# An mLSTM with a channel-mixing MLP: the attention matmuls of a chunk beside the MLP, moved into one run on TensorE

### What does this kernel compute?

```python
for t in range(S):
    m_new = np.maximum(f_gate[:, :, t] + m, i_gate[:, :, t])
    f_stab = np.exp(f_gate[:, :, t] + m - m_new)
    i_stab = np.exp(i_gate[:, :, t] - m_new)
    m = m_new
    C = f_stab[..., None, None] * C + i_stab[..., None, None] * np.einsum('bhd,bhe->bhde', vt, kt)
    n = f_stab[..., None] * n + i_stab[..., None] * kt
    h_tilde = np.einsum('bhde,bhe->bhd', C, qt)
    denom = np.maximum(np.abs(np.einsum('bhd,bhd->bh', n, qt)[..., None]), 1.0)
    y[:, :, t] = 1 / (1 + np.exp(-o_gate[:, :, t])) * h_tilde / denom
...
xt = x.transpose(0, 2, 1)                       # x: the heads of y side by side
u = x + (xt @ U @ V).transpose(0, 2, 1)
out = u + np.maximum(u @ w_ch1, 0.0) @ w_ch2
```

### Which lines change?

In `steady_chunk`, the turning back of chunk c's rows (`unturn`, `combine`) moves from the middle of chunk c to the beginning of chunk c + 1, and the scores of chunk c + 1 move from behind the update of chunk c to the front of the same chunk's run. TensorE then has in chunks 1 to 4 one run of attention matmuls without MLP matmuls between: transposes of the chunk before, scores of the next, state part, values, update. `finish` follows one chunk later, and the four parts of the decays are spread over the gaps. A chunk has five gaps in place of six (chunk 0: five as before), so that each holds a little more of the MLP. In chunk 5, the turning back of chunk 4 stands before the state part, and its `finish` just before the mixing stage.

```diff
     steps = []
     if c > 0:
+        steps += [("unturn", b, c - 1), ("combine", b, c - 1)]
+        steps += [("scores", b, c + 1)] if c < NC - 1 else []
         steps += [("inter", b, c), ("values", b, c)]
         if c < NC - 1:
             steps += [("update", b, c), ("lift", b, c), ("grow", b, c)]
             steps += [("keep", b, c + 1), ("wv", b, c + 1)] if c < NC - 2 else []
-            steps += [GAP, ("scores", b, c + 1)]
         else:
-            steps += [("lift", b, c)]
+            steps += [("lift", b, c), ("finish", b, c - 1)]
     later = at_chunk(b, c + PRING)
     exps = [on("decay", later, part) for part in range(QUARTERS)]
     if c == NC - 1:
         return steps + exps[0] + exps[1] + exps[2] + exps[3]
-    steps += [GAP, ("unturn", b, c), ("combine", b, c)] + exps[0] + exps[1]
-    steps += [GAP, ("weigh", b, c + 1, 0), ("weigh", b, c + 1, 1)] + exps[2] + exps[3] + [GAP, ("finish", b, c), GAP]
+    steps += [GAP] + exps[0] + ([("finish", b, c - 1)] if c else []) + [GAP] + exps[1]
+    steps += [GAP, ("weigh", b, c + 1, 0), ("weigh", b, c + 1, 1)] + exps[2] + [GAP] + exps[3]
     return steps + ([("fade", b, c + 2)] if c + 2 < NC else []) + [GAP]
```

### What does the profiler show before the change?

How to read it: one execution, slowest core, us unless ns; L and a number is a source line. 1 busy time by engine, 2 the same in 40 slices (tenths; PEclk the granted TensorE clock), 3 DMA queues, 4 the chain that set the end, 5 groups by cost and what they waited for, 6 DMA issues and landing times.

```text
span 386.0 us, 7611 instructions
## 1 busy us (share of the span) xinstructions
PE 359.8 (93%) x3093; PEld 326.8 (85%) x3093; DVE 185.3 (48%) x382; ACT 139.1 (36%) x353; POOL 94.6 (25%) x117
## 2 busy tenths in 40 slices
PE   7798757999999989999999989999999998999997
PEld 5677545899999968999999978999999877999996
DVE  6569965655525433635434443735443433331321
ACT  4548431844433430534343521544242101320310
POOL 4258634323413130414322140414330000000000
PEclk9859889999999999999999999999999998999999
DMA  6999995452464161443454261432110000000000
GB/s 188 263 304 309 304 231 157 137 156 82 135 197 152 64 176 58 135 121 99 140 174 153 83 186 43 137 103 77 58 37 2 17 19 17 0 19 17 19 17 34
DMA packets 23641, 44.58 MB, mean 115 GB/s; under 512 B 3048, under 2 KB 12888, under 8 KB 23608
## 3 DMA queue, kind: packets, MB, share of 16 engines
q1 hardware_dynamic: 23608, 44.11, 38.1%
HBM read 40.01 MB, written 4.09 MB: 114 GB/s over the span
## 4 chain that ended last, share of the span: by engine, by line
issue 40%; PE 38%; POOL 15%; DVE 2%; ACT 1%; DMA 1%; SPq 0%; POOLq 0%; DVEq 0%
PE ps_mlp L924 5%; PE ps_mlp L926 5%; PE ps_mlp L925 5%; PE ps_mlp L905 4%; POOL g_max L580 4%; PE ps_mlp L906 4%; PE ps_mlp L907 4%; POOL faded L613 3%; POOL kept_sb L603 3%; PE ps_scores L790 3%; POOL wv L598 2%; POOL y_sb L619 2%; PE ps_mlp L911 2%; PE ps_mlp L910 2%; PE ps_y L802 1%
## 5 line engine op out<-in xcount | busy, mean ns | idle before, releaser
L1125 DVE SCALAR_TENSOR_TENSOR h_lo<-ps_mlp,h_hi 128x384 fp32r<-128x384 f32 x80 | 44.4, 556 | 68.7 <-ACT h_hi L689 68.7
L924 PE MATMUL ps_mlp<-w_down_hi,h_hi 128*128 128x320 f32 x240 | 76.2, 317 | 0.4 <-DVE ut_lo L1120 0.4
L925 PE MATMUL ps_mlp<-w_down_lo,h_hi 128*128 128x320 f32 x240 | 73.9, 308 | 0.0
L926 PE MATMUL ps_mlp<-w_down_hi,h_lo 128*128 128x320 f32 x240 | 73.8, 308 | 0.0
L689 ACT ACTIVATE h_hi<-ps_mlp 128x384 fp32r<-128x384 f32 x80 | 39.1, 489 | 85.0 <-PE ps_mlp L911 85.0
L905 PE MATMUL ps_mlp<-ut_hi,w_up_hi 128*128 128x384 f32 x160 | 57.7, 361 | 0.8 <-DVE u_rows L1114 0.6
L907 PE MATMUL ps_mlp<-ut_hi,w_up_lo 128*128 128x384 f32 x160 | 54.4, 340 | 0.0
L906 PE MATMUL ps_mlp<-ut_lo,w_up_hi 128*128 128x384 f32 x160 | 54.4, 340 | 0.0
L619 POOL TENSOR_TENSOR y_sb<-y_sb,den 128x320 f32<-128x320 f32 x24 | 17.3, 722 | 120.7 <-DVE den L1092 120.7
L924 PEld LDWEIGHTS ps_mlp<-w_down_hi,h_hi 128*128 128x128 f32 x240 | 45.0, 188 | 1.7 <-DVE ut_lo L1120 0.6
L683 ACT ACTIVATE probs<-g_max,gate_cols 128x128 f32<-128x128 f32 x144 | 45.3, 391 | 0.1
(11 more groups left out here) (90 smaller groups left out, 509.0 us busy)
## 6 DMA issues: line engine op xcount, KB each, us to landing
qk<-qk_heads SPq DMA_DIRECT2D x24, 448.0 KB, 4.3
g_max<-gate_rows SPq DMA_DIRECT2D x18, 512.0 KB, 3.9
kv<-kv_rows SPq DMA_DIRECT2D x24, 324.0 KB, 4.7
o_sb<-o_rows SPq DMA_DIRECT2D x8, 480.0 KB, 4.3
out<-out_sb SPq DMA_DIRECT2D x24, 160.0 KB, 1.8
faded<-state_decays SPq DMA_DIRECT2D x40, 80.0 KB
scratch<-w_down SPq DMA_DIRECT2D x5, 320.0 KB, 7.9
g_max<-w_up SPq DMA_DIRECT2D x4, 320.0 KB, 6.7
```

The source lines that it names most:

```text
L924: pe.matmul(o, h_hi[:, m, ts], w_down_hi[:, m], start=(m == 0), stop=False)
L925: pe.matmul(o, h_hi[:, m, ts], w_down_lo[:, m], start=False, stop=False)
L926: last = pe.matmul(o, h_lo[:, m, ts], w_down_hi[:, m], start=False, stop=(m == NM - 1))
L1125: dve.scalar_tensor_tensor(out=h_lo[:, m], in0=bank(use, BT), scalar=0.0, in1=h_hi[:, m].bitcast(F32), op0=ALU.max, op1=ALU.subtract).then ...
```

### How fast was the old version?

| what | before |
|---|---|
| median of 3 runs | 386.88 us |
| profiled execution, its own time | 387.7 us |
| its span | 386.0 us |
| PE (TensorE matmul) busy | 359.8 us, 93% |
| DVE (VectorE) busy | 185.3 us, 48% |
| ACT (ScalarE) busy | 139.1 us, 36% |
| POOL (GpSimd) busy | 94.6 us, 25% |
| mean granted TensorE clock | 0.969 |

### Faster or slower?

The edit cost 1.7% of the run time.

The changed kernel takes 394.69 us (median of 6 runs, 393.59 to 398.38) against 387.79 us (median of 6 runs): a ratio of 1.0167, 95% interval 1.0114 to 1.022. It is slower by about 6.5 us by this ratio (the medians differ by 6.9 us); 389.5 us (385.8 to 393.0) had been forecast, against a kernel before of 386.88 us.

What follows compares the result with a forecast made beforehand. The prediction took TensorE, busy for 93% of the span, to bound the kernel in these chunks. Its terms, -4.9 + 2 + 1.8 + 3.9 = +2.8 us, gave 389.5 us, range 385.8 to 393.0.

Steps and rivals of the forecast that it cites:

- fewer interruptions of the MLP: Chunks 0 to 4: nine switches between MLP and attention removed per batch, 27 at 0.18 us, saving 4.9 us.
- new joints in the longer run: Transposes to scores and scores to state part: 24 at half an interruption's price, giving back about 2 us.
- chunks 1 and 4: state part waits for the copy: Where an up-projection precedes, about two chunks a batch: state part waits some 0.3 us for VectorE's copy, 1.8 us.
- chunk 5: both waits: Without scores, state part waits about 0.9 us, first mixing matmul some 0.4 us: 1.3 us x 3 = 3.9 us.
- chunk 5's second wait: First mixing matmul waits for chunk 4's finished rows, some 0.4 us beyond TensorE's remaining work.
- The forecast's 2.6 us from copy to finished rows: Chunk 5: copy, denominator, scaling and last step of chunk 4's rows take about 2.6 us from the copy's start.

### Why the prediction had the right sign and too small a size

**The main cause.** The change makes the kernel slower because it takes chunk 4's turning back of rows out of the MLP and puts it where nothing else is listed for TensorE between the steps that depend on each other. In chunk 5 TensorE's transposes of chunk 4's rows, VectorE's copy of them and TensorE's state part, which overwrites the copied banks, follow each other directly; right behind them come GpSimd's scaling, VectorE's last step on these rows and the first mixing matmul, which reads them. With only this part of the change in the kernel before, it took 392.3 us (median of 4 runs), 1.0123 of before, and the three stretches in which attention and MLP run side by side grew by 4.94 us; with only this part taken out of the changed kernel it took 388.18 us, 1.0033 of before, which cannot be told from no change, and 1.24 us of the 6.15 us stayed.

**Balance, three batches together.** The forecast added up what the change removes (interruptions: places where TensorE goes over from the MLP to an attention step and back) and what it adds (joints: places in the longer run where one kind of attention matmul follows another; and waits). Measured is from the starts of TensorE's matmuls in the two traces, a step lasting until the next one starts:

| term | forecast, us | measured, us |
|---|---|---|
| fewer interruptions of the MLP | -4.9 | -4.7 |
| new joints in the longer run | +2 | +2.1 |
| chunks 1 and 4: state part waits for the copy | +1.8 | +1.3 |
| chunk 5: both waits | +3.9 | +5.7 |
| MLP transposes: a bank wait that the scores used to cover | none | +1.8 |
| sum (of the unrounded terms) | +2.8 | +6.1 |

The forecast fell short in two terms: it had chunk 5's second wait, for finished rows, too short in two of three batches, and it put nothing for the PSUM banks behind the MLP's transposes. Together they are 3.6 us, somewhat more than the gap of 3.3 us between the two sums; the sign came out because the wait for the copy and chunk 5's chain were seen.

**Interruptions: right.** The up- and down-projections of the three stretches took 4.7 us less. The forecast had counted 27 interruptions at 0.18 us.

**Joints: right in sum, by luck.** The forecast had counted 24 joints at half the price of an interruption. Half of them cost as much as a whole one, the other half nothing that shows. The transposes take 0.528 us up to the scores behind them, where they took 0.355 up to an up-projection: 0.17 us in 12 places. Scores and state part follow each other without loss where no wait falls between: the scores take 1.09 us there, as before.

**The copy behind the scores: right in place, smaller in fact.** The forecast had the state part wait 0.3 us in two chunks of a batch, those that an up-projection precedes, because the state part overwrites the banks that VectorE copies. It was 0.21 us, in just these two: the scores took 1.30 in place of 1.09 us. The timeline of the changed kernel in chunk 1 shows the copy behind the split of the up-projection on VectorE, and the state part behind the copy:

```profile
170.49 0.60 PE L831 MATMUL ps_y<-ident,yt_sb 128*128 128x128 f32 x4
...
171.02 1.16 PE L792 MATMUL ps_scores<-qk 40*128 40x128 f32 x16
...
171.21 0.56 DVE L1127 SCALAR_TENSOR_TENSOR h_lo<-ps_mlp,h_hi 128x384 fp32r<-128x384 f32 x1 [0.83 <-ACT h_hi L691]
171.69 0.49 DVE L1084 COPY y_sb<-ps_y 128x328 f32<-128x328 f32 x1
...
172.32 0.65 PE L822 MATMUL ps_y<-faded,state 40*41 40x128 f32 x16
```

**Chunk 5: mis-sized, by a step taken from a quiet place.** The forecast had two waits, 0.9 us for the copy and 0.4 us for the finished rows, in each batch. The first measured 0.99 us. The second was 0.37 us in batch 3, but 1.17 us in batches 1 and 2. There GpSimd, done with the scaling, masks the decay rows of a later chunk just when VectorE finishes chunk 4's rows, and the last step took 1.28 us against 0.49. With that mask held back until the last step was done, the step took 0.49 us in all three batches and the stretches of batches 1 and 2 were 0.76 and 0.79 us shorter. The kernel before had the sign of it: of its 24 last steps the shortest took 0.48 us and the median 1.09. All 16 that began while a GpSimd operation ran ended 0.34 or 0.35 us after that operation, however early they had begun, and the other eight took 0.48 or 0.49 us. In its chunk 4 of batch 2 the step took 0.48 us; it began just after the mask's end:

```profile
216.04 1.10 POOL L580 TENSOR_SCALAR_AFFINE_SELECT g_max<-g_max 128x1024 f32<-128x1024 f32 x1
...
217.18 0.48 DVE L1101 SCALAR_TENSOR_TENSOR x_sb<-o_sb,y_sb 128x320 f32<-128x320 f32 x1
```

The longer ones cost nothing in the three stretches there, since TensorE never stood still in them. The forecast's 2.6 us from copy to finished rows held only where GpSimd was at rest: from the copy's start to the end of the last step it was 2.55 us in batch 3 and 3.34 us in batch 2.

**The MLP's transposes: missed.** The forecast asked what waits inside the longer run, not what the removed steps had covered. Before, chunk 3's scores stood between the MLP's nine transposes and the next down-projection, and gave ScalarE and VectorE 1.09 us in which to empty the first of the three PSUM banks. After, the down-projection follows directly and waits 0.52 us for that bank; the transposes took 1.72 us up to it in place of 1.13. With the third transposing step moved between the halves of the down-projection the wait was gone, and the three stretches were together 2.1 us shorter, somewhat more than the 1.8 us of this term.

### What carries over to other kernels?

Work of a small side stage that lies in gaps of a large one can be worth more than the interruption it costs, when its own steps depend on each other through other engines: gathering it saved 0.17 us an interruption here and made waits of 0.2 to 1.2 us. Before steps are moved, ask for each of them what will stand between it and the next step that needs its result, and also what its matmuls covered in the place that they leave. A duration that goes into such a chain is to be taken beside the neighbours that the step will have in its new place: if one line's times run from 0.48 to 1.29 us, look at what ran beside the long ones.

### What did the runs show of the hardware?

**VectorE's last step waited for GpSimd's operation to end.** In the changed kernel's chunk 5 of batch 2 VectorE's last step, with both inputs in SBUF, began 0.15 us after GpSimd's mask and ended 0.34 us after it (225.60 + 1.28 = 226.88 against 225.45 + 1.09 = 226.54), so that most of its 1.28 us, against 0.49 with nothing beside it, passed in waiting. The up-projection's split on VectorE, with one input in PSUM, took 0.55 us, its usual length, in the kernel before beside a GpSimd operation on SBUF:

```profile
162.53 1.30 POOL L613 TENSOR_TENSOR faded<-faded,qk 104x512 f32<-104x512 f32 x1
...
162.62 0.55 DVE L1125 SCALAR_TENSOR_TENSOR h_lo<-ps_mlp,h_hi 128x384 fp32r<-128x384 f32 x1
...
163.09 1.09 DVE L1101 SCALAR_TENSOR_TENSOR x_sb<-o_sb,y_sb 128x320 f32<-128x320 f32 x1
```

while the last step, beside the same operation, took 1.09 us and ended 0.35 us after it. The Trainium skill, page "SBUF — State Buffer", section "SBUF: two separate sides", states that VectorE and GpSimd share one pair of ports as an exclusive lock, which a VectorE operation with two SBUF inputs needs against a GpSimd operation that reads SBUF, and that the later one is blocked for the whole of the other. Both rows above agree with it.

**The granted clock of the same matmuls differed between runs.** In the last batch's first 80 up-projection matmuls, beside which the change moves nothing, TensorE's granted clock was 0.89 on average in the kernel before, between its two levels of 1.2 and 2.4 GHz, and they took 15.73 us; in the changed kernel it was 1.00, the 2.4 GHz, over a window of the same matmuls:

```profile
324.97:340.70 15.73, 15.73 (x80) 15.73 (x81) 5.76 (x11) 4.43 (x9) 0.00 (x0) 0.89 0.00 0
```

```profile
332.50:346.70 14.20, 14.18 (x80) 14.19 (x81) 5.78 (x11) 4.43 (x9) 0.00 (x0) 1.00 0.00 0
```

In both, TensorE had a wait just before: the mixing's last three matmuls took 1.94 us up to the next start. The kernel with the MLP's transposes split, whose last batch is listed as in the changed kernel, ran them at 0.89 too, in 15.72 us. So 1.5 us of the difference between two single spans is not the change's. The part before the first stretch varied more, from 68.4 to 75.2 us over six profiles of kernels that do the same there; why was not tried. Both are reasons to judge a change of a few microseconds by the stretch in which it acts, beside the timed runs.
